# Two output blocks of two tiles by seven block products instead of eight, with split weights and their sums streamed from DRAM

**Profiler page.** One profiled execution on the slowest core, in us unless ns is written; L12 is line 12 of the kernel. 1 busy time (PEld: TensorE's weight loads), 2 busy tenths in 40 slices (PEclk: granted clock), 3 DMA queues, 4 the chain that ended last, 5 costly groups with the idle time before them and its releaser, 6 DMA issues.

```text
span 1170.5 us, 15889 instructions
## 1 busy us (share of the span) xinstructions
PE 1166.0 (100%) x5318; PEld 978.2 (84%) x5318; DVE 850.6 (73%) x1445; ACT 366.5 (31%) x592; POOL 40.6 (3%) x28
## 2 busy tenths in 40 slices
PE   9999999999999999999999999999999999999999
PEld 7888888888888888888888888888888888888998
DVE  6888675865966767677586586676767758658666
ACT  7866522321411421321232141142132123113122
POOL 4710000000000000000000000000000000000000
PEclk9999999999999999999999999999999999999999
DMA  9613120010011001002001001100100100100100
GB/s 372 212 56 107 37 36 1 1 32 4 0 18 18 0 7 29 0 0 36 0 0 31 5 0 18 18 0 4 31 0 0 31 0 0 19 1 1 18 1 14
DMA packets 102154, 33.91 MB, mean 29 GB/s; under 512 B 89200, under 2 KB 97520, under 8 KB 102128
## 3 DMA queue, kind: packets, MB, share of 16 engines
q1 hardware_dynamic: 101696, 33.05, 11.1%
q10 hardware_dynamic: 432, 0.52, 0.1%
HBM read 27.40 MB, written 6.16 MB: 29 GB/s over the span
## 4 chain that ended last, share of the span: by engine, by line
PE 99%; DMA 1%; SPq 0%; issue 0%; ACT 0%
PE ring L1114 51%; PE out_acc L1148 20%; PE y_acc L1148 16%; PE ring L1130 3%; PE out_acc L1098 2%; PE y_acc L1047 2%; PE y_acc L1057 1%; PE out_acc L1204 1%; DMA qk_in<-in_q_dram 1%; PE y_acc L1210 0%; PE out_acc L1212 0%; SPq L400 0%; PE y_acc L1114 0%; PE y_acc L1336 0%; PE y_acc L1212 0%; PE out_acc L1336 0%
## 5 line engine op out<-in xcount | busy, mean ns | idle before, releaser
L613 ACT ACTIVATE act<-ring 128x512 f32<-128x512 f32 (+1 forms) x333 | 196.3, 590 | 707.9 <-PE ring L1114 618.0
L1114 PE MATMUL ring<-y_hi,wl 128*128 128x512 f32 (+1 forms) x712 | 241.2, 385 | 0.0
L1148 PE MATMUL out_acc<-h_hi,wl 128*128 128x512 f32 x704 | 239.8, 389 | 0.0
L912 DVE TENSOR_TENSOR h_lo<-act,h_hi 128x512 fp32r<-128x512 f32 (+1 forms) x336 | 228.6, 681 | 10.9
L899 DVE TENSOR_TENSOR act<-ring,act 128x512 f32<-128x512 f32 (+1 forms) x141 | 94.9, 673 | 143.9 <-ACT act L613 143.8
L1114 PE MATMUL ring<-x_hi,wl 128*128 128x512 f32 (+1 forms) x576 | 186.4, 384 | 0.0
L908 DVE TENSOR_TENSOR act<-ring,act 128x512 f32<-128x512 f32 (+1 forms) x192 | 129.0, 672 | 77.9 <-ACT act L613 77.5
L1148 PEld LDWEIGHTS out_acc<-h_hi,wl 128*128 128x128 f32 x704 | 132.2, 188 | 27.5
L1114 PEld LDWEIGHTS ring<-y_hi,wl 128*128 128x128 f32 x712 | 133.5, 188 | 25.5
L1008 DVE CAST h_hi<-act 128x512 fp32r<-128x512 f32 (+1 forms) x308 | 129.7, 421 | 12.9
L1114 PE MATMUL ring<-y_lo,wl 128*128 128x512 f32 (+1 forms) x356 | 137.0, 385 | 0.0
(11 more groups left out here) (195 smaller groups left out, 1240.7 us busy)
## 6 DMA issues: line engine op xcount, KB each, us to landing
out_dram<-out_rows SPq DMA_DIRECT2D x88, 64.0 KB, 1.8
qk_in<-in_k_dram SPq DMA_DIRECT2D x9, 512.0 KB, 9.2
qk_in<-in_q_dram SPq DMA_DIRECT2D x9, 512.0 KB, 10.2
v_in<-in_v_dram SPq DMA_DIRECT2D x72, 64.0 KB, 2.2
w_in<-in_moe_w_out_dram SPq DMA_DIRECT2D x12, 256.0 KB, 3.0
w_in<-in_moe_w_in_dram SPq DMA_DIRECT2D x8, 256.0 KB, 3.3
w_in<-in_moe_w_gate_dram SPq DMA_DIRECT2D x6, 256.0 KB, 3.9
w_in<-in_moe_w_val_dram SPq DMA_DIRECT2D x6, 256.0 KB, 5.0
```

What stands on the lines that cost most here:

```text
L613: nc.scalar.activation(act[:, u % RING, 0:width], bank(t, name)[:, 0:width], func).then_inc(act_ready, 1)
L912: nc.vector.tensor_tensor(h_lo[:, u % RING, 0:width], act[:, u % RING, 0:width], f32(h_hi[:, u % RING, 0:width]), ALU.subtract).then_inc(h ...
L1114: ins = nc.tensor.matmul(bank(t, name)[:, 0:width], weights(c, w_part), (hi if part else lo)[:, c, 0:width], start=c == 0 and w_part and part,
L1148: ins = nc.tensor.matmul(acc[:, d, 0:width], down_weight(kind, f, d, w_part), (h_hi if part else h_lo)[:, u % RING, 0:width], start=f == 0 ...
```

**Starting point.**

| | before |
|---|---|
| time, median of 3 | 1172.26 us |
| the three times | 1172.78, 1171.89, 1172.26 us |
| span of the profiled execution | 1170.5 us (its own time is not told apart from the three) |
| TensorE busy | 1166.0 us (100%) |
| VectorE busy | 850.6 us (73%) |
| ScalarE busy | 366.5 us (31%) |
| GpSimd busy | 40.6 us (3%) |
| granted TensorE clock | 9 tenths or more in every slice |
| DMA | 33.91 MB, 29 GB/s |

**Task.**

```python
def _attn_ref(q, k, v, tau):            # (1, 6016, 256)
    qn = q / (np.linalg.norm(q, axis=1, keepdims=True) + 1e-06)
    kn = k / (np.linalg.norm(k, axis=1, keepdims=True) + 1e-06)
    s = kn.transpose(0, 2, 1) @ qn / tau
    a = np.exp(s - s.max(-1, keepdims=True))
    a /= a.sum(-1, keepdims=True) + 1e-09
    return v @ a                        # a is 256 x 256
def _moe_ref(x, w_gate, w_val, w_out, rms_g):   # 256 -> 1536 -> 256
    xn = x / np.sqrt(np.mean(x * x, axis=-1, keepdims=True) + 1e-06) * rms_g
    g = xn @ w_gate
    return (g / (1.0 + np.exp(-g))) * (xn @ w_val) @ w_out
def _moe2_ref(x, w_in, w_out):                  # 256 -> 2048 -> 256
    h = x @ w_in
    return (h - np.tanh(h)) @ w_out
```

**Modification.** Tiles 1 to 10 run as five pairs; tile 0 and the short last tile run alone, as before. In a pair, a group computes two output blocks (gate and value of a gated unit, or two wide units) for two tiles. Its 2x2 by 2x2 block product is done with the seven products P1 to P7 of the Strassen-Winograd form, in place of eight. They need four block sums of the weights, four of the inputs, and sums of the results: P1 and P5 are copied out of PSUM by ScalarE, P2, P3 and P4 are accumulated on the banks of P1 or P6, P5 and P7, VectorE adds `u_sum`, `t_sum`, `c21` and `c12`, and GpSimd adds `c22`. P2's bank is the first block of the result. GpSimd also takes the second tile's gate and value products, some subtractions and low parts.

The eight blocks of a group, in high and low parts, are 1 MB in the DRAM tensor `combined`, twenty groups in all. During tile 0 SyncE stores the plain ones and loads the raw weights again, GpSimd makes the sums (`combine`), and SyncE stores these. From pair 1 on GpSimd issues one load of 1 MB a group into three buffers; the short tile streams only the plain half. The down weights stay in SBUF. The four inputs of the second network and their sums are made at the turn from the gated to the wide groups; those of the next pair next to the wide groups.

```diff
+P1, P6, P5, P7, P2, P4, P3 = range(PARTS)
+PART_ORDER = (P1, P6, P5, P7, P2, P4, P3)
+TURN_ORDER = (P1, P5, P6, P7, P2, P3, P4)
...
+X_ORDER = (B11, T1, B21, T2, T3, B22, T4)
+Y_ORDER = (B11, B21, T1, T2, T3, B22, T4)
+OPERAND = {P1: B11, P2: B21, P3: B22, P4: T4, P5: T1, P6: T2, P7: T3}
+COMBINED = {P1: (1, 0), P2: (1, 1), P4: (1, 3), P6: (0, 0), P3: (0, 1), P7: (0, 2), P5: (0, 3)}
...
+    combined = nc.dram_tensor("combined", (GROUPS, P, 2 * BLOCK), F32, kind="Internal").ap()
...
+            def store_set(c, s, hi, lo, stored):
+                for h, part in ((0, hi), (1, lo)):
+                    for j in range(2):
+                        sp.dma_start(set_rows(c, j, s, h), quarters(f32(part))[:, :, j, :]).then_inc(stored, 16)
+            def store_plain(c):
+                n = place[set_place[c]]
+                if n < EARLY:
+                    sp.wait_ge(early_pool, POOL_EARLY[n])
+                elif n == EARLY:
+                    sp.wait_ge(late_pool, 2)
+                else:
+                    sp.wait_ge(w_ready, n - EARLY)
+                store_set(c, 1, weight(set_place[c], True), weight(set_place[c], False), plain_stored[c])
+            def load_raw(c):
+                if c < 2:
+                    sp.wait_ge(bank_full, before(0, ("value", 2 * c + 1)) + 1)
+                    sp.wait_ge(plain_stored[c], SET_DMAS)
+                else:
+                    sp.wait_ge(sums_stored[c - 2], SET_DMAS)
+                kind, at = set_place[c]
+                for r, part in enumerate(block_parts(set_place[c])):
+                    dst = sums_raw(c)
+                    if kind == "up2":
+                        dst = dst.rearrange("p (e k n) -> p k e n", e=2, k=KC)[:, r]
+                    else:
+                        dst = dst.rearrange("p (w k n) -> p w k n", w=2, k=KC)[:, r]
+                    sp.dma_start(dst, part).then_inc(raw_loaded[c % 2], 16)
+            def store_sums(c):
+                sp.wait_ge(combined_ready, c + 1)
+                store_set(c, 0, sums_hi(c), sums_lo(c), sums_stored[c])
...
+            load_block(7)
+            load_raw(0)
+            load_raw(1)
+            store_sums(0)
+            load_block(8)
+            store_plain(3)
+            load_raw(2)
+            load_block(9)
+            store_plain(4)
+            store_sums(1)
...
+            load_block(16)
+            store_sums(7)
+            load_raw(9)
+            store_plain(8)
+            store_sums(8)
+            store_plain(9)
+            store_sums(9)
...
+            def combine(c):
+                raw = sums_raw(c).rearrange("p (q n) -> p q n", q=4)
+                pool.wait_ge(raw_loaded[c % 2], 32 * (c // 2 + 1))
+                for n, (into, a, b, op) in enumerate(((3, 2, 3, ALU.add), (2, 0, 2, ALU.subtract),
+                                                      (0, 3, 0, ALU.subtract), (1, 1, 0, ALU.subtract))):
+                    if n > 0:
+                        pool.wait_ge(combine_step, 4 * c + n)
+                    nc.gpsimd.tensor_tensor(raw[:, into, :], raw[:, a, :], raw[:, b, :], op).then_inc(combine_step, 1)
+                pool.wait_ge(combine_step, 4 * c + 4)
+                nc.gpsimd.tensor_copy(sums_hi(c), sums_raw(c)).then_inc(combined_hi, 1)
+                pool.wait_ge(combined_hi, c + 1)
+                nc.gpsimd.tensor_tensor(sums_lo(c), sums_raw(c), f32(sums_hi(c)),
+                                        ALU.subtract).then_inc(combined_ready, 1)
+            def load_group(p, i):
+                n = group_base(p) + i
+                if n < STREAMED:
+                    if n < 2:
+                        pool.wait_ge(sums_stored[SETS - 2 + n], SET_DMAS)
+                    else:
+                        pool.wait_ge(bank_full, before(0, ("value", 5)) + 1)
+                        pool.wait_ge(plain_stored[2], SET_DMAS)
+                elif n < group_base(PAIRS + 1) + STREAMED:
+                    pool.wait_ge(product_done, (n - STREAMED + 1) * PARTS)
+                else:
+                    f = i - STREAMED
+                    pool.wait_ge(bank_full, before(LAST, ("value", f) if f < G else ("hidden", 2 * (f - G) + 1)) + 1)
+                if p == 1 and i % 2 == 0:
+                    pool.wait_ge(plain_stored[i // 2], SET_DMAS)
+                    pool.wait_ge(sums_stored[i // 2], SET_DMAS)
+                cols = slice(0 if p <= PAIRS else BLOCK, 2 * BLOCK)
+                pool.dma_start(stream[:, n % STREAMED, cols], combined[i][:, cols]).then_inc(
+                    stream_loaded[n % STREAMED], 16)
+            for c in range(SETS):
+                combine(c)
+            load_group(1, 0)
+            load_group(1, 1)
+            def gate_second(p, f):
+                slot = act[:, gated_slot(f, 1), :]
+                pool.wait_ge(curve_ready[1], unit_count(p, f, 1))
+                nc.gpsimd.tensor_tensor(slot, c12, slot, ALU.mult).then_inc(second_gated, 1)
+                pool.wait_ge(second_gated, gated_count(p, f))
+                nc.gpsimd.tensor_tensor(slot, c22, slot, ALU.mult).then_inc(unit_made[1], 1)
...
+            def both_sums(p, i):
+                n = group_base(p) + i + 1
+                pool.wait_ge(sum_u, n)
+                pool.wait_ge(sum_t, n)
+                if i == G:
+                    pool.wait_ge(unit_made[1], n - 1)
+                elif n > 1:
+                    pool.wait_ge(*(curve_ready[3], wide_count(p, i - G - 1)) if i > G else
+                                 (curve_ready[3], wide_count(p - 1, WIDE_GROUPS - 1)) if i == 0 else
+                                 (unit_made[1], n - 1))
+                    if i == 0 or i > G:
+                        pool.wait_ge(unit_made[3], wide_base(p) + max(i - G, 0))
+                nc.gpsimd.tensor_tensor(c22, u_sum[i % 2], t_sum, ALU.add).then_inc(c22_ready, 1)
...
+            def second_curve(p, f):
+                act_e.wait_ge(c12_ready, group_base(p) + f + 1)
+                curve(p, f, 1, ACT.Sigmoid, c12)
+            def copy_p1(p, i):
+                n = group_base(p) + i
+                if n >= 2:
+                    act_e.wait_ge(c12_ready, n - 1)
+                    act_e.wait_ge(c21_ready, n - 1)
+                    act_e.wait_ge(c22_ready, n - 1)
+                act_e.wait_ge(product_done, products(p, i, P1))
+                nc.scalar.copy(u_sum[i % 2], part_bank(i, P1)).then_inc(p1_copied, 1)
+            def copy_p5(p, i):
+                n = group_base(p) + i
+                if n >= 1:
+                    act_e.wait_ge(c22_ready, n)
+                act_e.wait_ge(product_done, products(p, i, P5))
+                nc.scalar.copy(t_sum, part_bank(i, P5)).then_inc(p5_copied, 1)
...
+            def low_block(p, i, k):
+                dve.wait_ge(unit_hi[k], unit_count(p, i, k))
+                slot = unit_slot(i, k)
+                nc.vector.tensor_tensor(h_lo[:, slot, :], act[:, curve_slot(i, k), :], f32(h_hi[:, slot, :]),
+                                        ALU.subtract).then_inc(unit_lo[k], 1)
+            def add_u(p, i):
+                dve.wait_ge(p1_copied, group_base(p) + i + 1)
+                dve.wait_ge(product_done, products(p, i, P6))
+                nc.vector.tensor_tensor(u_sum[i % 2], u_sum[i % 2], part_bank(i, P6), ALU.add).then_inc(sum_u, 1)
+            def add_t(p, i):
+                dve.wait_ge(p5_copied, group_base(p) + i + 1)
+                dve.wait_ge(product_done, products(p, i, P7))
+                nc.vector.tensor_tensor(t_sum, t_sum, part_bank(i, P7), ALU.add).then_inc(sum_t, 1)
+            def make_c21(p, i):
+                dve.wait_ge(sum_u, group_base(p) + i + 1)
+                dve.wait_ge(product_done, products(p, i, P4))
+                nc.vector.tensor_tensor(c21, u_sum[i % 2], part_bank(i, P4), ALU.add).then_inc(c21_ready, 1)
+            def make_c12(p, i):
+                n = group_base(p) + i
+                if n > 0:
+                    if 0 < i <= G:
+                        dve.wait_ge(second_gated, gated_count(p, i - 1))
+                    else:
+                        dve.wait_ge(unit_made[1], n)
+                dve.wait_ge(product_done, products(p, i, P3))
+                nc.vector.tensor_tensor(c12, u_sum[i % 2], part_bank(i, P3), ALU.add).then_inc(c12_ready, 1)
...
+                y_low(p, B11)
+                y_low(p, B21)
+                dve.wait_ge(y_copied, 2 * p)
+                y_made(dve, p, B12)
+                nc.vector.tensor_tensor(y_t1, y_raw(B12), y_t1, ALU.subtract).then_inc(y_diff, 1)
+                dve.wait_ge(y_diff, 4 * p - 3)
+                y_made(dve, p, B22)
+                dve.wait_ge(pair_stored[0], TILE_DMAS * p)
+                nc.vector.tensor_tensor(y_t2, y_raw(B22), y_t1, ALU.subtract).then_inc(y_diff, 1)
+                y_low(p, T1)
+                nc.vector.tensor_tensor(y_t3, y_raw(B22), y_t3, ALU.subtract).then_inc(y_diff, 1)
+                y_low(p, T2)
+                y_low(p, T3)
```

(242 more changed lines are left out.)

782 lines of the change are left out of this document (640 added, 142 removed).

**Predicted.** The prediction took TensorE, busy all 91 us of its window, to set the time where the change acts. Its terms summed as 1172 - 68 + 8 + 20 + 3 + 17 = 1152 us, range 1124 to 1188 us.

**After the run.** The edit cost 5.1% of the run time.

The kernel after takes 1231.98 us, the kernel before 1172.12 us in the same comparison: a ratio of 1.0508 with a 95% interval of [1.0493, 1.0523]. It is 60 us slower; 20 us faster was forecast.

What follows compares the result with a forecast made beforehand.

Steps and rivals of the forecast that it cites:

- The saving: On TensorE in the pairs: 420 up-projection matmuls in place of 480, 13.6 us a pair, 68 us for five pairs.
- The gated groups: Chain after P2 takes 5.2 us against 5.4 us available: 0 to 0.3 us stall a group, about 8 us over 60.
- The turns: At each turn to the second network, operand differences run serially through VectorE and ScalarE: about 4 us a pair, 20 us.
- The wide groups: Wide groups of the pairs, 10.2 us each, fit their work, with about 3 us lost.
- The time before the first pair: Preparation beside tile 0, 83 us or more from near 65 us, leaves TensorE idle 12 to 25 us, say 17.
- The other side: Hand-overs miss TensorE by 0.6 us per gated group (36 us), preparation ends 30 us late: about 1193 us; slower 0.23.

**Why the prediction was wrong.**

It said that seven products for eight take 68 us off TensorE, that 48 us come back (8 in the gated groups, 20 at the turns, 3 in the wide groups, 17 before the first pair), and that the kernel takes 1152 us. It took 1232 us. The main cause is that two of these terms, the wide groups and the time before the first pair, were far too small. GpSimd's new vector work in the pairs, beside VectorE, costs 49.2 us: with that work cut to 16 columns the kernel took 1182.8 us. The preparation of the streamed weights beside tile 0 costs 45.6 us: with its stores and sums both cut short the kernel took 1186.4 us. Either alone leaves it slower than the 1172.1 us of before. Both taken away would make about 1232.0 - 49.2 - 45.6 = 1137 us, an estimate that takes the two as independent and that no run made.

**The saving held.** A pair has 780 matmuls in place of 840. With GpSimd's work narrow, a gated group took 7.48 us and a wide one 10.2 us, which is 33 and 45 matmuls at the old step of 0.2267 us.

**The gated groups held in number, and that was luck.** The sum of durations said 5.2 us of chain against 5.4 us of time, and 8 us of stall in all from hand-overs that just miss. Measured were 1.4 us a pair, 7 us in five. But with GpSimd's work narrow these groups lost nothing (7.48 us each), and in two successive gated groups of the timeline a short wait of TensorE (0.18 and 0.21 us) ends with a low part of VectorE that took 1.30 and 0.91 us in place of 0.69. The 7 us came from the work of GpSimd beside VectorE and not from the forecast hand-overs.

**The turns held.** Foreseen were 4 us for each turn from the gated to the wide groups. With GpSimd narrow a pair took 181.2 us, 4.4 us over its 176.8 us of matmuls, nearly all of it in the first two wide groups, where the operands of the second network are made one after the other.

**The wide groups failed, by more than ten times.** Foreseen was that they fit, with 3 us lost in five pairs. The eight groups of a pair in which TensorE has four down blocks to do (the last seven, all wide, and the first of the next pair) lost 10.6 us in each of pairs 2 to 4, about 9.4 us of it outside the turn; over the five pairs that makes some 39 us. The step that failed is the price of a VectorE operation: about 0.69 us for each of them was read from a tile in which GpSimd did nothing.

Beside GpSimd that price holds only with a PSUM operand. A subtraction of two SBUF tiles that began while GpSimd computed ended 0.55 us after GpSimd did, in all 140 cases that were caught so, and GpSimd's own 1.28 us became 1.6 to 1.8 us in return where it began beside such an operation. With GpSimd's work narrow, all 240 low parts took 0.65 to 0.70 us. With computations of full width put back, on data that nobody uses, the mean of the low parts was 0.95 us again and the kernel took 1238.6 us.

Per pair the low parts alone cost (0.98 - 0.69) x 48 = 14 us of VectorE. The gated groups had room for it. The wide groups have four blocks, the preparation of the next `x` (single low parts of 1.77 to 1.92 us) and four GpSimd computations, and no room was left. How much of the 49.2 us is this lengthening, and how much the lateness of GpSimd's own results behind it, stays open. The trace before held the sign, in small: two low parts of tile 0 began beside a GpSimd operation there, and they too ended 0.55 us after it, but both had begun near its end and took 0.68 and 0.76 us, and the mean of their line was 692 ns.

By the Trainium skill, "SBUF — State Buffer", section "SBUF: two separate sides", VectorE and GpSimd share one pair of SBUF ports as an exclusive lock; a VectorE operation with two SBUF inputs takes it against a GpSimd operation that reads SBUF, and the loser waits until the other's instruction ends. This case's traces agree: the end 0.55 us after GpSimd's, GpSimd's end 1.15 us after VectorE's where it came second, the unharmed 0.67 to 0.69 us of operations with a PSUM operand, and the return of the loss with work of no use.

**The time before the first pair failed, in size.** Foreseen was that the preparation ends 17 us after tile 0 had ended at 147 us, so a first pair near 164 us. It began at 198.2 us. The term was 17 us of idle TensorE; the delay was 53.1 us, and the preparation accounts for 41 to 43 us of it (pair 1 began at 156.8 us without any preparation, at 155.0 us with stores and sums cut short). Several things were missed.

The transfers were counted as 25 MB, but tile 0 loads its own weights too, and between 52 and 198 us 33.4 MB moved; at the 223 GB/s for a share of 0.79 that the window shows, full use would be 282 GB/s and 33.4 MB take 118 us, not 83, by this estimate. A set of sums took GpSimd 6.6 to 9.4 us, against 6 to 7 foreseen.

Then the preparation was placed next to tile 0 as if that ran undisturbed. TensorE waited instead: 27 us for low parts of tile 0's units and 8 us for one weight block. Of the 53.1 us, 37 are idle TensorE, and most of the other 16 is its clock, which the sum had at nothing: it stood at 1.2 GHz for about 39 us in and behind these gaps (means of 0.90 and 0.80 in two windows), and there matmuls follow each other every 0.43 us (as between 179 and 181 us) in place of 0.2267.

Last, stores and sums were taken as two stages that mostly overlap. But in the program they alternate through two buffers and one queue of SyncE, in which the loads of tile 0's weights stand too: cutting the stores alone gained 18.5 us at the start of pair 1, the sums alone 7.6 us, both 43.2 us. With the stores short, the longest wait of TensorE ended with a weight block whose load SyncE could issue only behind a store that waited for GpSimd's sums. Moving these loads to another queue, with the stores as they were, gained 3 us. What the buffers, the queue and GpSimd's hold on VectorE each add was not taken apart.

**The other side was named in part.** It was to be reached by 30 us at the start and by hand-overs that miss TensorE in every gated group, 1193 us. The late start is right in kind, though it came 53 us late and not 30; the hand-overs of the gated groups were not the trouble.

With stores and sums cut short the first pair still began at 155.0 us against 145.1 us for the tile in its place before. Of these 10 us about 2.7 us is the `x` of a second tile, 12 matmuls that are made earlier, and 4.4 us are waits of TensorE for low parts in tile 0. About 2 us more go to the clock, an estimate from its mean of 0.98 between 52 and 150 us. Why the low parts were late in that run stays open.

**What to carry to other kernels.**

Before moving vector work to GpSimd, mark the VectorE operations with two SBUF inputs: each low part here that met a GpSimd computation lasted until that ended and half a microsecond more, so price such operations by the pair and not by the row of a stretch in which GpSimd is idle. Where an engine's work is cut by an algorithm of more sums, look at the stage with the least idle time on the helpers, since the average hides it (here the 7.5 us groups lost little and the 10.2 us groups much). Work put "beside" a full stage that shares its transfers and its helpers must be added with that stage's own bytes, and two coupled stages should be cut both at once before either is cleared.

**What the runs showed of the hardware.**

VectorE's low parts of 128x512 from two SBUF tiles took 0.68 to 0.69 us free and 0.82 to 1.55 us in the 140 cases where a GpSimd computation caught them, 1.77 to 1.92 us for those of the inputs; operations with a PSUM operand took 0.67 to 0.69 us beside GpSimd. GpSimd's computation of 128x512 took 1.27 to 1.31 us free and up to 1.82 us beside them; all 55 products with `c22` began beside a low part and ended 1.15 to 1.17 us after it. Stores and loads in the preparation come to about 282 GB/s at full share of the DMA engines, an estimate from 223 GB/s at 0.79.
